# GpSimd's two waits for VectorE in the prelude of an attention and gated-MLP kernel

### What does this kernel compute?

```python
# q, k, v: (2, 6016, 256)
qn = q / (np.linalg.norm(q, axis=1, keepdims=True) + 1e-06)
kn = k / (np.linalg.norm(k, axis=1, keepdims=True) + 1e-06)
s = kn.transpose(0, 2, 1) @ qn / tau
a = np.exp(s - s.max(-1, keepdims=True))
a /= a.sum(-1, keepdims=True) + 1e-09
x = (v @ a).reshape(12032, 256)
# x: (12032, 256); w_gate, w_val: (256, 1536); w_out: (1536, 256)
xn = x / np.sqrt(np.mean(x * x, axis=-1, keepdims=True) + 1e-06) * rms_g
g = xn @ w_gate
silu = g * (1.0 / (1.0 + np.exp(-g)))
out = (silu * (xn @ w_val)) @ w_out
```

### What was edited?

Two waits of GpSimd are taken out: the one for the diagonal of the norms ahead of piece 3, and the one for the first two low parts of v ahead of `piece_lo(4)`. All else stays, GpSimd's order and the other waits too. Both waits stood for work whose results these GpSimd instructions don't read.

```diff
             for u in range(UNITS):
-                if u == EARLY:
-                    pool.wait_ge(diag_done, 1)
                 sum_piece(u)
-                if u == EARLY + 1:
-                    pool.wait_ge(vt_done, 2)
                 piece_lo(u)
                 if u > 0:
                     sum_lo(u - 1)
             sum_lo(UNITS - 1)
```

### What does the profiler show before the change?

How to read it: one execution, slowest core, us unless ns; L and a number is a source line. 1 busy time by engine, 2 the same in 40 slices (tenths; PEclk the granted TensorE clock), 3 DMA queues, 4 the chain that set the end, 5 groups by cost and what they waited for, 6 DMA issues and landing times.

```text
span 1246.9 us, 16853 instructions
## 1 busy us (share of the span) xinstructions
PE 1227.6 (98%) x5734; PEld 1029.4 (83%) x5734; DVE 818.8 (66%) x1410; ACT 669.0 (54%) x1315; POOL 852.7 (68%) x684
## 2 busy tenths in 40 slices
PE   8999999999999999999999999999999999999997
PEld 7887887887887887888888888888888888788897
DVE  4746677677677677766666666756756757656665
ACT  7684655555555554654455455454454455454443
POOL 2684777678678678658658748758767766856753
PEclk9999999999999999999999999999999999999999
DMA  9985262262362341224224224224224214113221
GB/s 359 343 289 172 68 169 58 85 170 60 90 162 72 77 119 51 68 77 93 68 67 104 59 60 102 68 68 102 68 68 102 68 52 110 52 47 89 57 62 43
DMA packets 190727, 127.72 MB, mean 102 GB/s; under 512 B 148914, under 2 KB 174770, under 8 KB 190642
## 3 DMA queue, kind: packets, MB, share of 16 engines
q1 hardware_dynamic: 190642, 126.65, 36.8%
HBM read 99.88 MB, written 26.74 MB: 102 GB/s over the span
## 4 chain that ended last, share of the span: by engine, by line
PE 86%; POOL 7%; DVE 2%; issue 2%; ACT 1%; DMA 0%; POOLq 0%; SPq 0%; ACTq 0%; DVEq 0%
PE ps_rp L621 35%; PE ps_out L621 27%; PE ps_qx L621 19%; PE ps_out L635 5%; POOL xo_lo L509 3%; POOL vs L522 2%; POOL hid_lo L515 1%; DVE vs L1308 1%; ACT xo_hi L956 0%; DMA raw<-in_k_dram 0%; DVE gs L1308 0%; DVE s_norm L1187 0%; DVE vs L1416 0%; POOL wc_lo L457 0%; DVE vs L1390 0%
## 5 line engine op out<-in xcount | busy, mean ns | idle before, releaser
L515 POOL TENSOR_TENSOR hid_lo<-vs,hid_hi 128x512 fp32r<-128x512 f32 (+1 forms) x287 | 383.7, 1355 | 145.1 <-ACT hid_hi L973 144.8
L621 PE MATMUL ps_out<-hid_hi,wo 128*128 128x512 f32 (+1 forms) x1152 | 419.9, 385 | 1.7 <-POOL hid_lo L515 1.7
L973 ACT ACTIVATE hid_hi<-vs 128x512 fp32r<-128x512 f32 (+1 forms) x288 | 173.1, 618 | 217.2 <-POOL vs L522 138.3
L621 PE MATMUL ps_rp<-xo_hi,wc_hi 128*128 128x512 f32 (+1 forms) x720 | 282.1, 392 | 6.2 <-DVE gs L1308 2.8
L621 PE MATMUL ps_rp<-xo_lo,wc_hi 128*128 128x512 f32 (+1 forms) x720 | 277.6, 386 | 0.0
L621 PE MATMUL ps_rp<-xo_hi,wc_lo 128*128 128x512 f32 (+1 forms) x720 | 277.1, 385 | 0.0
L1308 DVE TENSOR_TENSOR gs<-gs,ps_rp 128x512 f32<-128x512 f32 (+1 forms) x216 | 145.5, 674 | 166.9 <-PE ps_rp L621 149.7
L621 PEld LDWEIGHTS ps_out<-hid_hi,wo 128*128 128x128 f32 x1152 | 216.0, 188 | 44.5 <-POOL hid_lo L515 2.9
L621 PE MATMUL ps_out<-hid_lo,wo 128*128 128x512 f32 (+1 forms) x576 | 221.6, 385 | 0.0
L966 ACT ACTIVATE gs<-gs 128x512 f32<-128x512 f32 (+1 forms) x216 | 134.0, 620 | 121.5 <-DVE gs L1308 119.7
L1308 DVE TENSOR_TENSOR vs<-vs,ps_rp 128x512 f32<-128x512 f32 (+1 forms) x216 | 145.8, 675 | 67.6 <-PE ps_rp L621 53.2
(11 more groups left out here) (147 smaller groups left out, 1618.8 us busy)
## 6 DMA issues: line engine op xcount, KB each, us to landing
wo<-wo_rows SPq DMA_DIRECT2D x70, 512.0 KB, 3.9
io<-in_v_dram SPq DMA_DIRECT2D x88, 128.0 KB, 4.5
out_dram<-out_t SPq DMA_DIRECT2D x88, 128.0 KB, 2.7
raw<-in_q_dram SPq DMA_DIRECT2D x21, 512.0 KB, 6.5
raw<-in_k_dram SPq DMA_DIRECT2D x21, 512.0 KB, 7.4
x_rows<-io SPq DMA_DIRECT2D x20, 512.0 KB, 2.9
io<-x_rows SPq DMA_DIRECT2D x80, 128.0 KB, 2.9
fresh<-in_q_dram SPq DMA_DIRECT2D x39, 128.0 KB, 2.7
```

What stands on the lines that cost most here:

```text
L515: nc.gpsimd.tensor_tensor(hid_lo[:, item, 0:w], src[:, 0:w], fl(hid_hi[:, item, 0:w]), ALU.subtract)\
L621: last = nc.tensor.matmul(ps, lhs[a], rhs[c], start=start and i == 0, stop=stop and i == 2, skip_group_check=goes_on)
L973: nc.scalar.activation(hid_hi[:, item, 0:w], src[:, 0:w], ACT.Copy).then_inc(hid_hi_done, 1)
```

### How long did it take before?

| what | value |
|---|---|
| median of three runs | 1248.76 us |
| the profiled execution's own time | 1248.67 us |
| its span in the trace | 1246.9 us |
| TensorE busy (matmul) | 1227.6 us, 98% |
| GpSimd busy | 852.7 us, 68% |
| VectorE busy | 818.8 us, 66% |
| ScalarE busy | 669.0 us, 54% |
| the chain that ended last | TensorE 86%, GpSimd 7%, VectorE 2%, issue 2%, ScalarE 1% |
| mean DMA rate | 102 GB/s |

### Did it help?

The edit hardly moved the run time (+0.40%).

The changed kernel took 1255.05 us (median of four runs, 1252.12 to 1257.03 us) beside 1249.28 us for the kernel before (1248.63 to 1250.31 us). The ratio is 1.0040, with a 95% interval of 1.0028 to 1.0052: slower, where no difference was forecast. In larger sets of runs further down, the kernel before has medians of 1249.95 to 1250.26 us and reaches up to 1254.3 us, and the changed one 1254.4 to 1254.8 us.

The account below looks back on a forecast made before the run. The prediction took TensorE's chain and dense work to set the end, with ScalarE's 0.50 us wait for GpSimd the only gain on the path: 1248.76 - 0.5 = 1248.3 us, range 1247.1 to 1249.7 us.

Parts of the forecast that it names:

- strongest way to slower: Two halves of attention's low part and v's first low part each wait 1 us for GpSimd: 3 us, 1251.3 us.
- the sum: Whole kernel: 1248.76 us less the 0.5 us wait at ScalarE gives 1248.3 us; instructions are moved, none added.
- The gain of 0.5 us: ScalarE's 0.50 us wait for GpSimd before rounding piece 3's sums goes, below the 0.84 us TensorE could take.
- the diagonal could pay out of its room: Norms' diagonal, ready 3.6 us before TensorE spreads the norms, may pay about 1 us of contention from that.
- GpSimd's head start ends in other waits: GpSimd gets piece 3 about 6 us, piece 4's low parts about 4 us earlier; the rest ends waiting for ScalarE.

### Why was the prediction wrong?

The main cause of the loss is the removal of the second of the two waits, which kept GpSimd still while VectorE made the attention's low part and the first two low parts of v. The first one kept it still until the diagonal of the norms was written. With the second wait alone taken out the kernel took 1252.99 us in one set of runs and 1254.54 us in another, beside about 1250.0 us for the kernel before and 1254.4 to 1254.8 us with both out; with the first alone out it took 1250.12 us. The typical loss is 4.4 to 4.8 us, and it has two parts: VectorE's 2.55 us, and about 2 us more, which the rows (1.3 to 2.8 us) put down to TensorE's clock.

- **VectorE waits for GpSimd on the path, 2.55 us.** The prediction named this as its strongest way to slower, with 3 us paid and 1251.3 us, and then gave slower a chance of 0.05 and left this out of the sum. That is the step that failed: the sum treated VectorE's instructions as if they kept their lengths beside a working GpSimd, though one row of the kernel before (a 128x2 operation that took 1.17 us beside GpSimd's 128x512 subtractions) already showed that they don't. The prediction read that row rightly: with GpSimd still, in the kernel after, the same operation took 0.17 us. Its 3 us were near the 2.55 us measured; what was wrong was to leave them out. The attention's low part took 2.35 us in place of 0.88 us, and from its start to the first v piece it was 4.18 us in place of 1.63 us. The cause is GpSimd's reading of SBUF, as far as subtractions against memsets show it: with the kernel before left as it was and four useless GpSimd subtractions put beside these instructions, the time was 1255.94 us; with five memsets in the same place, which read nothing, 1250.04 us and VectorE at its old 0.89 and 1.28 us. Eleven memsets, which lie beside all of these instructions, left them at 0.88 and 1.29 us as well. The Trainium skill, page "SBUF — State Buffer", section "Who interferes with whom", states this rule: a VectorE instruction with two SBUF inputs contends with a GpSimd instruction that reads SBUF, not with one that only writes it. These runs agree, for the low parts' subtractions as for the scaled one of the attention.
- **TensorE's clock falls, up to 2.8 us more.** This was in no part of the prediction, neither in the sum nor in the way to slower, whose 1251.3 us stayed well below the measured 1255.05 us. Behind its longer wait (3.49 us against 0.84 us) TensorE ran at half clock, granted 0.50 between 74 and 78 us; 12 matmuls took 2.90 us against 1.67 us and the next 16 took 5.00 us against 3.46 us. With both waits out and 24 useless matmuls in TensorE's wait, the granted clock was 1.00 from 72 to 80 us, the way from the first v piece to the MLP took 30.77 us (30.84 us in the kernel before), and the kernel took 1252.47 us. That is the first part without the second. The kernel with the second wait alone out took 1252.99 us in the same set of runs and 1254.54 us in another, so how much the clock costs in a typical run stays open. In the six profiles where TensorE waited 3.10 to 3.75 us there, the way to the MLP was 1.3 to 2.8 us longer; in one with both waits out where it waited 2.58 us, it lost nothing. It shows from run to run as well: of 20 runs with both waits out, the six with a granted clock of 0.999 or more over the whole run took 1251.5 to 1254.4 us, the other fourteen 1253.2 to 1257.4 us. The Trainium skill, page "TensorE: Matmul & The Clock Gate", section "HAM oscillation — how this bites in real kernels", describes such a fall behind waits for loads; here the wait was for VectorE, and the traces agree.
- **The gain of 0.5 us was hardly there to take.** It was read from one profile, in which TensorE spread the norms at 59.90 us and ScalarE then waited 0.50 us for GpSimd. In the other profiles loads came later, TensorE spread the norms between 61.1 and 62.9 us, and by then GpSimd had finished even with the first wait in place: in all five of those profiles that keep it, ScalarE began to round the sums 0.28 us after it had begun to copy the spread (0.89 us in the kernel before), and waited for nobody. With the first wait alone out the ratio is 0.9999.
- **That the diagonal could pay out of its room was right.** It took 1.5 to 2.6 us in place of 0.48 us and cost nothing: 1250.12 us with the first wait alone out, and no gain (1254.23 us against 1254.38 us) when it alone was kept clear with both waits out.
- **That GpSimd's head start ends in other waits was right.** In the kernel after, GpSimd began piece 3 at 51.35 us and then waited 6.62 us for ScalarE's scaling of piece 4. With both waits out and the second put back one step later, behind the low parts of piece 4, GpSimd kept the head start up to there and the kernel took 1249.87 us, a ratio of 0.9996.

Of the 8.3 us between the two profiled spans, 1.7 us were there before any changed wait reached the path; a kernel with an unchanged median shows 1.3 us of them, from late loads. The last 1.3 us lie behind the start of the MLP, where TensorE's granted clock was 0.73 between 1245 and 1250 us while it was busy for 4.18 us of the five. The two other profiles of the changed kernel lack most of this (1146.0 and 1146.4 us from the MLP to the end, against 1147.5 us), and what brings it on was not tried.

### What carries over to other kernels?

A wait without a data dependence may still be there to keep two engines apart: before taking it out, look at which of VectorE's instructions on the critical path will then run beside GpSimd and whether both read SBUF, and put the full length of a GpSimd instruction into the sum for each. As an estimate from the rows, that is 0.73 us for each of the attention's two instructions and 1.26 us for the first low part of v, 2.7 us, where 2.55 us were measured. If TensorE waits for that path, count its clock too, since a wait that grows by 2.5 us here cost up to 5.3 us. The wait need only cover the instructions on the path; the one for the diagonal could go, and moving the other one step later cost nothing.

### What did the runs show of the hardware?

- VectorE and GpSimd both grow when they meet. GpSimd's first sum of piece 5 took 1.17 us beside the low parts of v, and 0.73 us at the start of piece 3, while VectorE's instructions grew too. The two low parts of v took 2.89 us together, against 1.28 us.
- A VectorE instruction with one SBUF tensor as input met GpSimd too: the two scalings of the 128x128 identity took 2.33 us beside 128x512 GpSimd subtractions, and 0.48 us with GpSimd still. The 128x2 operation with one such input took 1.17 us beside them, and 0.17 us with GpSimd still. The Trainium skill, page "SBUF — State Buffer", section "Who interferes with whom", states that a `tensor_scalar` instruction can enter a mode in which it contends with GpSimd; no row here shows in which mode these ran. The small operations ahead of them, on PSUM and 128x4, kept their 0.16 to 0.17 us beside GpSimd's 128x256 instructions.
- TensorE's clock fell behind each of six waits of 3.10 to 3.75 us, and not behind one of 2.58 us; the time lost after it was 1.3 to 2.8 us, and did not follow the length of the wait (2.75 us behind 3.25 us, 1.58 us behind 3.68 us).
